# Keys laid out in groups of 32 tokens and 8 memory keys, and the w1 loads moved four units back

**Profiler page.** One profiled execution on the slowest core, in us unless ns is written; L12 is line 12 of the kernel. 1 busy time (PEld: TensorE's weight loads), 2 busy tenths in 40 slices (PEclk: granted clock), 3 DMA queues, 4 the chain that ended last, 5 costly groups with the idle time before them and its releaser, 6 DMA issues.

```text
span 535.2 us, 12596 instructions
## 1 busy us (share of the span) xinstructions
PE 474.0 (89%) x5441; PEld 358.0 (67%) x5441; DVE 262.4 (49%) x481; ACT 188.8 (35%) x350; POOL 24.5 (5%) x29
## 2 busy tenths in 40 slices
PE   3978788978885898856999999999999999999997
PEld 3856655856653233334887888888888888888885
DVE  2244365364374320079765644644464464446443
ACT  1232233332243011073654434343434343434340
POOL 2000000000000000087000000000000000000000
PEclk9997887698696599978999999999999999999999
DMA  8977767676667299940000100200020020002002
GB/s 307 385 272 262 279 262 291 229 283 252 234 234 282 110 366 426 421 201 0 1 1 21 60 1 0 78 0 0 0 78 0 0 78 0 0 0 80 0 2 78
DMA packets 13533, 74.61 MB, mean 139 GB/s; under 512 B 2224, under 2 KB 2224, under 8 KB 9392
## 3 DMA queue, kind: packets, MB, share of 16 engines
q1 hardware_dynamic: 13488, 73.93, 35.6%
HBM read 67.63 MB, written 6.29 MB: 138 GB/s over the span
## 4 chain that ended last, share of the span: by engine, by line
PE 85%; DVE 6%; issue 5%; ACT 3%; DMA 1%; DVEq 0%; ACTq 0%
PE bank L876 16%; PE bank L877 16%; PE bank L878 16%; PE bank L667 5%; PE bank L867 4%; PE bank L690 4%; PE bank L662 4%; PE bank L677 3%; PE bank L806 3%; PE bank L830 3%; PE bank L702 3%; PE bank L714 3%; PE bank L736 2%; DVE sqr L610 1%; DVE wo_lo L619 1%
## 5 line engine op out<-in xcount | busy, mean ns | idle before, releaser
L876 PE MATMUL bank<-wo_hi,g_hi 128*128 128x512 f32 x384 | 152.5, 397 | 8.0 <-DVE g_lo L614 4.6
L877 PE MATMUL bank<-wo_lo,g_hi 128*128 128x512 f32 x384 | 151.7, 395 | 0.0
L878 PE MATMUL bank<-wo_hi,g_lo 128*128 128x512 f32 x384 | 150.6, 392 | 0.0
L610 DVE TENSOR_TENSOR sqr<-relu 128x512 f32<-128x512 f32 x96 | 69.6, 725 | 111.7 <-ACT relu L396 111.7
L396 ACT ACTIVATE relu<-bank 128x512 f32<-128x512 f32 x96 | 57.4, 598 | 160.7 <-PE bank L867 156.4
L876 PEld LDWEIGHTS bank<-wo_hi,g_hi 128*128 128x128 f32 x384 | 72.8, 190 | 26.0 <-issue 9.8
L877 PEld LDWEIGHTS bank<-wo_lo,g_hi 128*128 128x128 f32 x384 | 73.0, 190 | 16.2 <-issue 0.2
L878 PEld LDWEIGHTS bank<-wo_hi,g_lo 128*128 128x128 f32 x384 | 72.8, 190 | 16.2
L614 DVE TENSOR_TENSOR g_lo<-sqr,g_hi 128x512 fp32r<-128x512 f32 x96 | 69.3, 722 | 3.9
L399 ACT ACTIVATE g_hi<-relu 128x512 fp32r<-128x512 f32 x96 | 60.8, 633 | 3.1
L421 DVE TENSOR_REDUCE smax<-bank 128x6 f32<-128x384 f32 x32 | 17.7, 552 | 55.4 <-PE bank L667 55.4
(11 more groups left out here) (101 smaller groups left out, 341.4 us busy)
## 6 DMA issues: line engine op xcount, KB each, us to landing
ring<-in_w SPq DMA_DIRECT2D x16, 1024.0 KB, 9.1
qkT<-in_qk SPq DMA_DIRECT2D x16, 784.0 KB, 7.3
v_win<-in_v SPq DMA_DIRECT2D x16, 780.0 KB, 5.3
ring<-in_w SPq DMA_DIRECT2D x5, 2048.0 KB, 13.4
w_first<-in_w SPq DMA_DIRECT2D x3, 2048.0 KB, 8.7
out<-y_out SPq DMA_DIRECT2D x24, 256.0 KB, 2.1
ring<-in_w_in SPq DMA_DIRECT2D x4, 1024.0 KB, 21.7
ring<-in_w_out SPq DMA_DIRECT2D x4, 1024.0 KB, 16.5
```

Source lines behind the costliest of these rows:

```text
L610: nc.vector.tensor_tensor(sqr[:, f % 2], relu[:, f % 2], relu[:, f % 2], ALU.mult).then_inc(sqr_ready, 1)
L876: nc.tensor.matmul(bank[t][:], g_hi[:, f % 4, cols], wo_hi[:, f], start=(f == 0), stop=False)
L877: nc.tensor.matmul(bank[t][:], g_hi[:, f % 4, cols], wo_lo[:, f], start=False, stop=False)
L878: last = nc.tensor.matmul(bank[t][:], g_lo[:, f % 4, cols], wo_hi[:, f], start=False, stop=(f == KF - 1))
```

**Old kernel.**

- time, median of 3 runs: 537.64 us (537.55 to 540.26)
- the profiled execution: 537.4 us, span 535.2 us
- TensorE matmuls (PE): 474.0 us busy, 89%, 5441 instructions
- VectorE (DVE): 262.4 us, 49%
- ScalarE (ACT): 188.8 us, 35%
- HBM: 67.63 MB read, 6.29 MB written

**Computes.**

```python
def _attn_ref(q, k, v, mem_k, mem_v):          # (4, 8, 768, 64), 8 memory keys
    for c in range(S // 32):
        l_start, r_end = max(0, c_start - 16), min(S, c_end + 8)
        k_full = np.concatenate([mem_k, k[:, :, l_start:r_end]], axis=2)
        v_full = np.concatenate([mem_v, v[:, :, l_start:r_end]], axis=2)
        a = softmax(scale * np.matmul(q_c, k_full.transpose(0, 1, 3, 2)))
        out[:, :, c_start:c_end] = np.matmul(a, v_full)

def _moe_ref(x, phi, w1, w2):                  # x (3072, 512), 32 slots, 8 experts of (512, 1024), (1024, 512)
    logits = x @ phi
    slot_input = softmax(logits, over tokens).T @ x
    slot_out[e] = np.maximum(slot_input[e] @ w1[e], 0) @ w2[e]
    return softmax(logits, over slots) @ slot_out

def _moe2_ref(x, w_in, w_out, s, b):           # w_in (512, 2048)
    return (s * np.maximum(x @ w_in, 0) ** 2 + b) @ w_out
```

**Patch.** The keys of a head were laid out as the whole padded row of tokens, with its 8 memory keys at the end. Now every group of 32 tokens is followed by the 8 memory keys, so that the 64 columns from the start of a group hold the chunk's band of 56 tokens with the memory keys in between; the values are laid out in the same order. The two kinds of score matmuls become one with 64 columns. The buffer of a unit grows from 1568 to 1752 columns, and there are three instead of four. The first w1 piece is loaded in unit 4 instead of unit 0, and the last four pieces follow the last load of values. An allocation is moved so that the region of the first w2 pieces stays large enough.

```diff
--- before.py
+++ after.py
@@ -22,9 +22,10 @@
     BAND = LEFT + CHUNK + RIGHT
     WIN = v.shape[1] // 2
     MEM = WIN - BAND
-    S = (qk.shape[2] - LEFT - RIGHT - MEM) // 2
+    NCH = v.shape[2] // (D + 1)
+    S = NCH * CHUNK
     QK = qk.shape[2]
-    NCH = S // CHUNK
+    STEP = CHUNK + MEM
     NT = S // P
     HALF = NT // 2
     G = P // CHUNK
@@ -48,9 +49,9 @@
     VC = D + 1
     REP = P // SLOTS
     XB = 6
-    NQ, NV = 4, 3
+    NQ, NV = 3, 3
     assert FK == HP and B == EXP // 2 and WIN == 64 and 2 * D == P and SLOTS * 4 == P and NF == 2 and NT == 6
-    assert GTOK == 2 * P and v.shape[2] == NCH * VC
+    assert GTOK == 2 * P and v.shape[2] == NCH * VC and QK == S + NCH * STEP + WIN - STEP
 
 
     out_t = out.rearrange("(n t p) c -> n t p c", t=TT, p=P)
@@ -105,6 +106,7 @@
     v_win = sb("v_win", [P, NV, NCH * VC], base=a)
     prob = sb("prob", [P, NT, P], base=a)
     probT = sb("probT", [P, NT, P], base=a)
+    a[0] = max(a[0], region + 3 * 4 * SLOT // 2)
     mrow = sb("mrow", [1, 8, ROWS], base=[a[0]])
     xT = sb("xT", [P, S], base=a)
     x_at = a[0]
@@ -142,9 +144,9 @@
 
         return qkT[a * D:(a + 1) * D, n % NQ, first:first + count]
 
-    def key(n, a, first, count):
-
-        return qkT[a * D:(a + 1) * D, n % NQ, S + first:S + first + count]
+    def keys(n, a, c):
+
+        return qkT[a * D:(a + 1) * D, n % NQ, S + c * STEP:S + c * STEP + WIN]
 
     def win(n, a, c):
 
@@ -236,13 +238,15 @@
             sp.dma_start(s_col[:], s_in.unsqueeze(0).to_broadcast([P, 1])).then_inc(const_loaded, 16)
             sp.dma_start(b_col[:], b_in.unsqueeze(0).to_broadcast([P, 1])).then_inc(const_loaded, 16)
             load_values(2)
-            load_qk(3)
             for n in range(UNITS):
                 if n + NQ < UNITS:
                     load_qk(n + NQ)
-                load_up(n)
+                if n >= 4:
+                    load_up(n - 4)
                 if n + NV < UNITS:
                     load_values(n + NV)
+            for n in range(UNITS - 4, UNITS):
+                load_up(n)
 
             sp.wait_ge(scores_made, 2 * UNITS)
             for i in range(EXP):
@@ -659,13 +663,8 @@
                 for c in range(NCH):
                     g, t = c % G, c // G
                     for a in range(2):
-                        nc.tensor.matmul(bank[SB[a]][g * CHUNK:(g + 1) * CHUNK, t * WIN:t * WIN + BAND],
-                                         query(n, a, c * CHUNK, CHUNK), key(n, a, c * CHUNK, BAND),
-                                         start=True, stop=True)
-                for t in range(NT):
-                    for a in range(2):
-                        last = nc.tensor.matmul(bank[SB[a]][:, t * WIN + BAND:(t + 1) * WIN], query(n, a, t * P, P),
-                                                key(n, a, LEFT + S + RIGHT, MEM), start=True, stop=True)
+                        last = nc.tensor.matmul(bank[SB[a]][g * CHUNK:(g + 1) * CHUNK, t * WIN:(t + 1) * WIN],
+                                                query(n, a, c * CHUNK, CHUNK), keys(n, a, c), start=True, stop=True)
                 last.then_inc(scores_made, 2)
 
             def prob_transposes(n, h):
@@ -921,17 +920,22 @@
     qt = q.reshape(units, 2, seq, d).transpose(0, 1, 3, 2)
 
     kk = k.reshape(units, 2, seq, d)
-    rows = np.concatenate([np.repeat(kk[:, :, :1], LEFT, 2), kk, np.repeat(kk[:, :, -1:], RIGHT, 2),
-                           mem_k.reshape(units, 2, mem, d)], 2)
-    qkt = np.concatenate([qt, rows.transpose(0, 1, 3, 2)], 3).reshape(units, 2 * d, 2 * seq + LEFT + RIGHT + mem)
+    rows = np.concatenate([np.repeat(kk[:, :, :1], LEFT, 2), kk, np.repeat(kk[:, :, -1:], RIGHT, 2)], 2)
+    memk = mem_k.reshape(units, 2, mem, d)
+    parts = []
+    for c in range(nch):
+        parts += [rows[:, :, c * CHUNK:(c + 1) * CHUNK], memk]
+    grouped = np.concatenate(parts + [rows[:, :, nch * CHUNK:]], 2)
+    qkt = np.concatenate([qt, grouped.transpose(0, 1, 3, 2)], 3).reshape(units, 2 * d, -1)
 
     vv = np.zeros((units, 2, LEFT + seq + RIGHT, d + 1), np.float32)
     vv[:, :, LEFT:LEFT + seq, :d] = v.reshape(units, 2, seq, d)
     vv[:, :, LEFT:LEFT + seq, d] = 1.0
     vw = np.ones((units, 2, band + mem, nch, d + 1), np.float32)
     for c in range(nch):
-        vw[:, :, :band, c] = vv[:, :, c * CHUNK:c * CHUNK + band]
-    vw[:, :, band:, :, :d] = mem_v.reshape(units, 2, mem, 1, d)
+        vw[:, :, :CHUNK, c] = vv[:, :, c * CHUNK:(c + 1) * CHUNK]
+        vw[:, :, CHUNK + mem:, c] = vv[:, :, (c + 1) * CHUNK:c * CHUNK + band]
+    vw[:, :, CHUNK:CHUNK + mem, :, :d] = mem_v.reshape(units, 2, mem, 1, d)
     vw = vw.reshape(units, 2 * (band + mem), nch * (d + 1))
 
     exp, feat, ff = w1.shape
```

**After the run.** Faster: a run takes 2.8% less time than it did.

| | before | after |
|---|---|---|
| time, median | 538.48 us (537.55 to 540.26) | 523.4 us (520.86 to 526.38) |
| ratio after / before | | 0.9718, 95% interval 0.9653 to 0.9783 |
| the profiled execution | 537.4 us, span 535.2 us | 521.99 us, span 519.8 us |
| first matmul of the experts starts at | 181.51 us | 166.15 us |

What follows compares the result with a forecast made beforehand. TensorE's matmuls were taken to bound the kernel where the change acts. From 537.6 us, 25 us net removed (27 less 2), 6 given back and 0.3 for larger loads gave 519 us, range 509 to 529.

Steps and rivals of the forecast that it cites:

- TensorE as the bound: In the attention, 60 to 106 us: the chain of waits lies on TensorE's matmuls nearly throughout; data arrive in time.
- What is removed: Attention scores: the 24 eight-column memory-key matmuls per unit go, about 27 us, all on the path.
- the wider matmuls: Remaining score matmuls grow from 56 to 64 columns: 0.12 us in 16 units, 2 us.
- What is given back: Mostly ahead of the values matmuls: instructions come late once the slow memory-key matmuls go; 6 us given back.
- The clock: TensorE's granted clock, 0.68 over 80 to 100 us, is no better than now.
- The loads: Moved w1 loads have room from unit 4 on, DMA share 0.72; larger queries and keys cost 0.3 us at start.
- The slower case: Loads from unit 4 late for scores, 2 us in 12 units; pauses halve the clock: 542 us; chance of slower 0.03.

**Why the prediction was right, and which term was mis-sized.**

**The main cause.** The kernel became 15.1 us faster (538.5 to 523.4 us) because the separate score matmuls for the memory keys are gone, and with them 768 of TensorE's instructions (matmuls and weight loads), in a stretch where TensorE waits for instructions. The profile shows the transfers of instructions, 16 KB each, falling from 38 to 35: 5.0 us for each. In the seven traces of this case, all 92 pauses of TensorE on "issue" that are longer than 1 us, in the first 200 us, end 1.2 to 1.6 us after such a transfer has landed. With 2304 instructions and 18.6 us of busy time added to the changed kernel, the time rose by 35.7 us, 4.0 us for each of 9 more transfers, and the longer "issue" makes more than half of that. With 320 instructions and 20.8 us of busy time added, it rose by only 10.2 us. So in the attention small matmuls cost by their number rather than by their busy time, and less than half of the 24.6 us of the added transposes, which bring few instructions, reached the end.

**TensorE as the bound: right in the place, half right in the kind.** The prediction said that the chain of waits lies on TensorE's matmuls. It does, but the pauses between them are part of the same limit. Between pauses TensorE got through some 508 matmuls and weight loads, or 252 or 758, in both kernels. Over 9 to 150 us it got through 3315 matmuls before and 3244 after, with 112.8 and 95.9 us of busy time: less work in the same number of instructions, in the same time.

**What is removed: 27 us, less 2 us for the wider matmuls.** Both terms were right: the removed group was 5.5% of the chain, 29 us, and the remaining score matmuls went from 21.0 to 22.8 us of busy time. But TensorE's whole part of the chain fell by more than these 25 us, from 85% of 535.2 to 81% of 519.8 us, about 34 us (each share is good to half a per cent, some 3 us). Of the rest, the values matmuls, which the change doesn't touch, make 5 us: from 3.9% to 3.1% of the chain, and from 25.6 to 22.8 us of busy time. The prediction had no such term, and why they got shorter isn't shown.

**What is given back: 6 us forecast, about 16 us measured.** This is the mis-sized term. "issue" rose from 5.2% to 8.4% of the chain (28 to 44 us), and the wait ahead of the values matmuls alone from 17.3 to 31.9 us. The prediction had named the mechanism, instructions that come late once the slow matmuls no longer give them time, but it took the giving back for a side effect, where it undid nearly half of what TensorE's part of the chain had lost.

**The sum, and the luck in it.** The forecast of 519 us was 4 us low, and the range of 509 to 529 held the result. The closeness is partly luck: 10 us too little was given back in the sum, and TensorE's matmuls lost some 9 us more than it had, so that two errors nearly cancel. A better estimate was at hand. Counting records between two pauses in the trace of the kernel before shows the fixed distance, 508 records in 10.3 us, two blocks; 768 / 256 = 3 blocks, at 10.3 / 2 us each, are 15 us, where the kernel lost 15.1. This was worked out with the result known, and it is rough: for the 2304 instructions added it gives 46 us, where 35.7 were measured, and for the 320 added 6 us, where 10.2 were.

**The clock.** Rightly taken to be no better than before: over 9 to 150 us the granted clock was 0.83 before and 0.84 after, though there were more pauses in between.

**The loads.** Moving only the w1 loads gave 538.03 us beside 538.29 for the kernel before (ratio 1.0015, 0.998 to 1.005), as forecast: no effect. The new keys with the old w1 order took 526.0 us, so they carry most of the gain; if the 2.6 us to the full change are real, these runs don't show it. The slower case, three buffers that come late, did not occur: in the trace after, the score matmuls wait for data only once, at the start, 5.4 us against 5.2 us before.

**How well the transfers of instructions are hidden.** The Trainium skill, "Runtime: NRT & Kernel Launch", section "Instruction fetch mechanics", says that instructions are refilled in blocks of 16 KiB, 256 instructions each; the traces agree, with 16 KB a transfer and pauses 252, 508 or 758 records apart. It also says that crossing such a boundary is "mostly hidden". Here it isn't: the pauses last up to 4.6 us in the kernel after, and "issue" is 8% of its chain. The measurement decides.

**What stays open.** Why a block takes 4 to 5 us. Its transfer took 0.9 to 1.7 us, TensorE went on 1.2 to 1.6 us after that, and two transfers never began under 3.3 us apart; in a long pause the transfer begins late, up to 2.3 us into it in the kernel after, and what it waits for isn't shown. With the w1 loads taken out of most of the attention (252 instead of 311 GB/s over 9 to 150 us) the wait ahead of the values matmuls was 37.2 us, not less, so those loads are not the reason (a single run). A stretch with no loads at all wasn't tried.

**What to carry to other kernels.**

Where an engine pauses on "issue" in the middle of a run of small instructions, count its records between pauses, and look whether a transfer of the instruction queue lands just before each pause ends. If the distance is constant, price a change by the instructions it removes or adds (here 4 to 5 us per 256 on TensorE, weight loads counted) before pricing it by busy time. Merging small matmuls into wider ones then pays even where the wider ones take longer, as here, and busy time taken out without instructions is likely to come back in part as "issue".

**What the runs showed of the hardware.**

- A run of small fp32 matmuls (two passes each, each with its weight load) outruns the supply of instructions: 96 matmuls and 96 weight loads took 1.44 us, while 508 records took about 10 us or more overall.
- Instructions arrive in transfers of 16 KB that take 0.9 to 1.7 us and began at least 3.3 us apart; each of 92 pauses on "issue" over 1 us ended 1.2 to 1.6 us after one had landed.
- The pauses did not shrink with less load traffic: at a DMA share of 0.61 a stretch of 508 records took 10.0 us, at 0.80 it took 10.5 us, and without w1 in the attention the longest pause was 5.4 us.
- Score matmuls of 64 instead of 56 columns took 22.8 instead of 21.0 us of busy time in all, and their 1536 weight loads 19.2 instead of 18.0 us.
